# A long convolution's first transform of the input in four 64x64 matmul tiles

## The diff under test

The 98 rows are put in order of even and odd, at partitions 0 to 48 and 64 to 112 (113 partitions, those between zero). For an input chunk each of the four matmuls becomes eight: two blocks of 64 columns of the data as weights, the real and the imaginary part of the table's first 49 columns, and the even and the odd rows, each at its own corner of the array. Even rows go to one PSUM bank and odd rows to another, with results eight elements apart. ScalarE copies the odd rows' bank to SBUF twice, once with its sign turned; DVE adds the even rows' bank to both in one operation of 784 elements. Filter chunks keep their matmuls, over 113 rows. The order of the chunks is four of the filter and eight of the input, four times; x and v are loaded for two chunks at once, in two halves.

```diff
+ROWS = 64 + HALF_R
+ROW_AT = np.concatenate([np.arange(HALF_R), 64 + np.arange(HALF_R)])
...
-    v_slots = carve(V_SLOTS, CH, P)[:R]
+    x_slots = gt_words.rearrange("p (b c n) -> p b c n", b=X_SLOTS, c=CH)
+    v_slots = carve(V_SLOTS, CH, P)
+    x_pairs, v_pairs = (m.rearrange("p (a b) c n -> p a (b c) n", b=2) for m in (x_slots, v_slots))
     stage_1_end = taken[0]
-    pos_sb = a_u[:, :HID * R]
+    pos_sb = a_u[:, :HID * ROWS]
+    FIRST_R = 9
+    odd_sb = h_words.rearrange("p h n -> p (h n)")[:, FIRST_R * CH * P:FIRST_R * CH * P + 4 * 8 * HALF_R].rearrange(
+        "p (s a w) -> p s a w", s=2, a=2)
...
-    order = "u" + "ruuru" * 8 + "u" * 7
-    chunks = [(kind, order[:n].count(kind)) for n, kind in enumerate(order)]
+    order = ("r" * 4 + "u" * 8) * 4
+    chunks = [(kind, (order[:n].count(kind) + (FIRST_R if kind == "r" else 0)) % (R_CHUNKS if kind == "r" else U_CHUNKS))
+              for n, kind in enumerate(order)]
...
-        def load_chunk(j):
-            at = slice(CH * j, CH * (j + 1))
-            if j >= X_SLOTS:
-                sp.wait_ge(spec_done, place["u", j - X_SLOTS] + 1)
-            sp.dma_start(x_slots[:, j % X_SLOTS], ap["x_seq"][:, at, :]).then_inc(x_loaded[j % X_SLOTS], 16)
-            wait(sp, u_ready, j - V_SLOTS + 1)
-            sp.dma_start(v_slots[:, j % V_SLOTS], ap["v_seq"][:, at, :]).then_inc(v_loaded[j % V_SLOTS], 16)
+        def load_pair(i):
+            at, x, v = slice(2 * CH * i, 2 * CH * (i + 1)), i % (X_SLOTS // 2), i % (V_SLOTS // 2)
+            if 2 * i >= X_SLOTS:
+                sp.wait_ge(spec_done, place["u", 2 * i - X_SLOTS + 1] + 1)
+            for odd in range(2):
+                rows, own = slice(HALF_R * odd, HALF_R * (odd + 1)), slice(64 * odd, 64 * odd + HALF_R)
+                sp.dma_start(x_pairs[own, x], ap["x_seq"][rows, at, :]).then_inc(x_loaded[x], 16)
+            wait(sp, u_ready, 2 * i - V_SLOTS + 2)
+            for odd in range(2):
+                rows, own = slice(HALF_R * odd, HALF_R * (odd + 1)), slice(64 * odd, 64 * odd + HALF_R)
+                sp.dma_start(v_pairs[own, v], ap["v_seq"][rows, at, :]).then_inc(v_loaded[v], 16)
...
-        step = HID // POS * R
+        step = HID // POS * ROWS
         for i in range(POS):
             at = slice(i * step, (i + 1) * step)
             sp.dma_start(pos_sb[:, at], ap["pos_t"][:, at]).then_inc(pos_loaded[i], 16)
-        for j in range(U_CHUNKS):
-            load_chunk(j)
+        sp.wait_ge(slots_cleared, 2)
+        for i in range(U_CHUNKS // 2):
+            load_pair(i)
...
-            x = x_slots[:, j % X_SLOTS]
-            pool.wait_ge(x_loaded[j % X_SLOTS], 16 * (j // X_SLOTS + 1))
-            pool.wait_ge(v_loaded[j % V_SLOTS], 16 * (j // V_SLOTS + 1))
-            nc.gpsimd.tensor_tensor(x, x, v_slots[:, j % V_SLOTS], ALU.mult).then_inc(u_ready, 1)
+            x = x_slots[:ROWS, j % X_SLOTS]
+            if j % 2 == 0:
+                pool.wait_ge(x_loaded[j % X_SLOTS // 2], 32 * (j // X_SLOTS + 1))
+                pool.wait_ge(v_loaded[j % V_SLOTS // 2], 32 * (j // V_SLOTS + 1))
+            nc.gpsimd.tensor_tensor(x, x, v_slots[:ROWS, j % V_SLOTS], ALU.mult).then_inc(u_ready, 1)
...
-                at = slice((8 * i + n) * R, (8 * i + n + 1) * R)
-                last = nc.tensor.matmul(two_banks(i % 4)[:R, n * P:(n + 1) * P], pos_sb[:, at], w1_sb,
+                at = slice((8 * i + n) * ROWS, (8 * i + n + 1) * ROWS)
+                last = nc.tensor.matmul(two_banks(i % 4)[:ROWS, n * P:(n + 1) * P], pos_sb[:, at], w1_sb,
...
-            for c in range(CH):
-                data = x_slots[:, j % X_SLOTS, c, :] if kind == "u" else h_sb[:, CH * j + c, :]
-                last = nc.tensor.matmul(two_banks(n % 3)[:, 256 * c:256 * c + 2 * R], data,
-                                        dft98_sb[:], start=True, stop=True)
+                for c in range(CH):
+                    for blk in range(NB):
+                        last = by_quarters(n, x_slots[:, j % X_SLOTS, c], c, blk)
+            else:
+                for c in range(CH):
+                    last = nc.tensor.matmul(two_banks(n % 3)[:, 256 * c:256 * c + 2 * R], h_sb[:, CH * j + c, :],
+                                            dft98_sb[:], start=True, stop=True)
             last.then_inc(spec_done, 1)
+
+        def by_quarters(n, data, c, blk):
+            first = CH * blk + c
+            for part in range(2):
+                for odd in range(2):
+                    rows = slice(64 * odd, 64 * odd + HALF_R)
+                    last = nc.tensor.matmul(ps[HALF[part], 2 * (n % 3) + odd, first:first + 8 * HALF_R - 7:8],
+                                            data[rows, N1 * blk:N1 * (blk + 1)], dft98_sb[rows, R * part:R * part + HALF_R],
+                                            start=True, stop=True, tile_position=(64 * odd, N1 * part))
+            return last
...
-            for part in range(2):
-                src, dst = stage1_part(n, 0, part)
-                last = nc.scalar.copy(dst, src)
+            if kind == "r":
+                for part in range(2):
+                    src, dst = stage1_part(n, j, 0, part)
+                    last = nc.scalar.copy(dst, src)
+            else:
+                if j >= 2:
+                    act.wait_ge(copied_1, place["u", j - 2] + 1)
+                odd_half = ps[:, 2 * (n % 3) + 1, :8 * HALF_R]
+                nc.scalar.copy(odd_sb[:, j % 2, 0], odd_half)
+                last = nc.scalar.activation(odd_sb[:, j % 2, 1], odd_half, ACT.Copy, scale=-1.0)
...
+        def add_odd_rows(n, j):
+            out = a_u_out[:, :, :, CH * j:CH * (j + 1)].rearrange("p (a k) b c -> p a k b c", a=2)
+            even = ps[:, 2 * (n % 3), :8 * HALF_R].rearrange("p (k b c) -> p k b c", c=CH, b=NB)
+            odd = odd_sb[:, j % 2].rearrange("p a (k b c) -> p a k b c", c=CH, b=NB)
+            nc.vector.tensor_tensor(out, even.unsqueeze(1).to_broadcast([P, 2, HALF_R, NB, CH]), odd, ALU.add
+                                    ).then_inc(copied_1, 1)
+
+        nc.vector.memset(x_slots[32:64], 0.0).then_inc(slots_cleared, 1)
+        nc.vector.memset(v_slots[32:64], 0.0).then_inc(slots_cleared, 1)
         for i in range(MLP_FILLS):
             window_fill(i)
         for n, (kind, j) in enumerate(chunks):
-            dve.wait_ge(spec_done, n + 1)
+            dve.wait_ge(copied_0, n + 1)
             if kind == "r":
-                dve.wait_ge(copied_0, n + 1)
                 add_shifted_block(n, j)
             else:
-                for part in range(2):
-                    src, dst = stage1_part(n, 1, part)
-                    last = nc.vector.tensor_copy(dst, src)
-                last.then_inc(copied_1, 1)
+                add_odd_rows(n, j)
...
+def spread_rows(m):
+    spread = np.zeros((ROWS, *m.shape[1:]), m.dtype)
+    spread[ROW_AT] = m[ROW_ORDER]
+    return spread
...
-    x_seq, v_seq = (m.transpose(1, 3, 0, 2).reshape(R, P, P) for m in (xp, vp))
-    pos_t = pp.transpose(0, 3, 2, 1).reshape(2 * pos_emb.shape[1], N // 2)
+    x_seq, v_seq = (m.transpose(1, 3, 0, 2).reshape(R, P, P)[ROW_ORDER] for m in (xp, vp))
+    pos_t = spread_rows(pp.transpose(1, 0, 3, 2).reshape(R, -1)).T.reshape(2 * pos_emb.shape[1], N1 * ROWS)
```

More of the change, by code:

```diff
@@ L536, in long_convolution @@
     w1_and_window, w2_sb = carve(2 * P), carve(2 * P)
-    w1_sb, window_sb = w1_and_window[:, :P], w1_and_window[:R, P:]
-    dft98_sb = carve(2 * R)[:R]
+    w1_sb, window_sb = w1_and_window[:, :P], w1_and_window[:ROWS, P:]
+    dft98_sb = carve(2 * R)[:ROWS]
     shared = taken[0]
     CH, X_SLOTS, V_SLOTS = 4, 8, 4
-    h_sb = carve(HID, P)[:R]
+    h_words = carve(HID, P)
+    h_sb = h_words[:ROWS]
     gt_words = gt[:].rearrange("p h b n w -> p (h b n w)")
-    x_slots = gt_words.rearrange("p (b c n) -> p b c n", b=X_SLOTS, c=CH)[:R]
-    v_slots = carve(V_SLOTS, CH, P)[:R]
+    x_slots = gt_words.rearrange("p (b c n) -> p b c n", b=X_SLOTS, c=CH)
+    v_slots = carve(V_SLOTS, CH, P)
+    x_pairs, v_pairs = (m.rearrange("p (a b) c n -> p a (b c) n", b=2) for m in (x_slots, v_slots))
     stage_1_end = taken[0]
-    pos_sb = a_u[:, :HID * R]
+    pos_sb = a_u[:, :HID * ROWS]
+    FIRST_R = 9
+    odd_sb = h_words.rearrange("p h n -> p (h n)")[:, FIRST_R * CH * P:FIRST_R * CH * P + 4 * 8 * HALF_R].rearrange(
+        "p (s a w) -> p s a w", s=2, a=2)
     taken[0] = shared
@@ L553, in long_convolution @@
     filt = carve(2, 2, 4 * P)
-    assert taken[0] <= shared + HID * P
+    assert taken[0] <= shared + FIRST_R * CH * P
     SUMS = 3
@@ L602, in long_convolution @@
     R_CHUNKS, U_CHUNKS = HID // CH, P // CH
-    order = "u" + "ruuru" * 8 + "u" * 7
-    chunks = [(kind, order[:n].count(kind)) for n, kind in enumerate(order)]
+    order = ("r" * 4 + "u" * 8) * 4
+    chunks = [(kind, (order[:n].count(kind) + (FIRST_R if kind == "r" else 0)) % (R_CHUNKS if kind == "r" else U_CHUNKS))
+              for n, kind in enumerate(order)]
```

(29 more changed lines are left out.)

## The program it belongs to

```python
def reference(x, v, pos_emb, w1, w2, moe_w_in, moe_w_out, moe2_w_in, moe2_w_out, moe2_alpha):
    # x, v: (1, 12480, 128); pos_emb: (12480, 64)
    h = (np.maximum(pos_emb @ w1, 0.0) @ w2) * np.exp(-0.01 * pos)[:, None]
    L = 2 * S
    y = np.fft.irfft(np.fft.rfft(x * v, n=L, axis=1) * np.fft.rfft(h, n=L, axis=0), n=L, axis=1)[:, :S, :]
    x = (x * y).reshape(S, 128)
    r = np.maximum(x @ moe_w_in, 0.0)                     # 128 -> 2048
    x = (r * r) @ moe_w_out                               # 2048 -> 128
    h = x @ moe2_w_in
    return (np.maximum(h, 0.0) + moe2_alpha * np.minimum(h, 0.0)) @ moe2_w_out
```

## The kernel as it stood

| | us |
|---|---|
| Time, median of 3 runs | 1364.1 (1361.94 to 1364.37) |
| The profiled execution | 1361.73, span 1359.6 |
| TensorE matmul busy | 1351.2 (99% of the span) |
| DVE busy | 1125.2 (83%) |
| ScalarE busy | 1128.3 (83%) |
| GpSimd busy | 180.1 (13%) |
| First to last first-transform matmul starts | 18.9 to 85.6 |
| Granted TensorE clock in every slice | 0.9 or more of full speed |

### Its profile

One profiled execution on the slowest core, in us unless ns is written; L12 is line 12 of the kernel. 1 busy time (PEld: TensorE's weight loads), 2 busy tenths in 40 slices (PEclk: granted clock), 3 DMA queues, 4 the chain that ended last, 5 costly groups with the idle time before them and its releaser, 6 DMA issues.

```text
span 1359.6 us, 20841 instructions
## 1 busy us (share of the span) xinstructions
PE 1351.2 (99%) x7391; PEld 1135.4 (84%) x7391; DVE 1125.2 (83%) x1409; ACT 1128.3 (83%) x1513; POOL 180.1 (13%) x200
## 2 busy tenths in 40 slices
PE   9999999999999999999999999999999999999999
PEld 8988888888888888888888888888888888888887
DVE  6889899568798879888888878887888878887888
ACT  3678888368888888888888888888888888888887
POOL 4547888310000000000000000000000000000000
PEclk9999999999999999999999999999999999999999
DMA  8548996620000000000000000000000000000000
GB/s 270 175 127 255 283 292 219 197 73 29 24 10 31 33 24 9 8 9 1 8 8 9 8 0 8 8 8 1 8 8 8 8 0 9 8 8 0 8 9 15
DMA packets 53551, 75.42 MB, mean 55 GB/s; under 512 B 5317, under 2 KB 37547, under 8 KB 53467
## 3 DMA queue, kind: packets, MB, share of 16 engines
q1 hardware_dynamic: 52299, 73.45, 17.0%
q10 hardware_dynamic: 1104, 0.73, 0.2%
q0 software_dynamic: 64, 0.07, 0.0%
HBM read 54.93 MB, written 19.23 MB: 55 GB/s over the span
## 4 chain that ended last, share of the span: by engine, by line
PE 95%; DVE 2%; ACT 1%; DMA 1%; issue 1%; POOL 0%; SPq 0%; ACTq 0%; DVEq 0%
PE ps L215 13%; PE ps L230 13%; PE ps L216 13%; PE ps L217 13%; PE ps L231 13%; PE ps L232 13%; PE ps L843 5%; PE ps L882 4%; PE ps L858 3%; PE ps L935 3%; PE ps L866 2%; PE ps L851 1%; PE ps L826 1%; DVE stage L431 0%; DVE g_lo L445 0%
## 5 line engine op out<-in xcount | busy, mean ns | idle before, releaser
L445 DVE TENSOR_TENSOR g_lo<-stage,g_hi 128x1024 fp32r<-128x1024 f32 (+2 forms) x196 | 234.8, 1198 | 150.1 <-ACT g_hi L340 149.5
L230 PE MATMUL ps<-g_hi,w_hi 128*128 128x512 f32 (+2 forms) x800 | 308.9, 386 | 1.1 <-DVE x_lo L421 0.7
L215 PE MATMUL ps<-x_hi,w_hi 128*128 128x512 f32 (+2 forms) x800 | 309.9, 387 | 0.0
L216 PE MATMUL ps<-x_hi,w_lo 128*128 128x512 f32 (+2 forms) x800 | 307.3, 384 | 0.0
L217 PE MATMUL ps<-x_lo,w_hi 128*128 128x512 f32 (+2 forms) x800 | 307.2, 384 | 0.0
L231 PE MATMUL ps<-g_hi,w_lo 128*128 128x512 f32 (+2 forms) x800 | 307.1, 384 | 0.0
L232 PE MATMUL ps<-g_lo,w_hi 128*128 128x512 f32 (+2 forms) x800 | 307.1, 384 | 0.0
L350 ACT ACTIVATE relu<-ps 128x1024 f32<-128x1024 f32 (+2 forms) x200 | 201.6, 1008 | 95.4 <-PE ps L217 93.0
L431 DVE SCALAR_TENSOR_TENSOR stage<-stage,alpha_sb 128x512 f32<-128x512 f32 (+2 forms) x400 | 276.5, 733 | 0.3
L383 ACT ACTIVATE stage<-ps,sign_sb 128x512 f32<-128x512 f32 (+2 forms) x400 | 250.8, 673 | 1.3 <-PE ps L217 0.3
L480 DVE TENSOR_TENSOR g_lo<-g,g_hi 128x1024 fp32r<-128x1024 f32 (+2 forms) x200 | 239.3, 1197 | 12.4 <-ACT g_hi L371 12.2
(11 more groups left out here) (71 smaller groups left out, 1277.6 us busy)
## 6 DMA issues: line engine op xcount, KB each, us to landing
g_dram<-work SPq DMA_DIRECT2D x48, 256.0 KB, 3.8
work<-dft_back SPq DMA_DIRECT2D x66, 128.0 KB, 3.8
gt<-g_dram SPq DMA_DIRECT2D x10, 784.0 KB
gt<-x_seq SPq DMA_DIRECT2D x32, 196.0 KB
work<-v_seq SPq DMA_DIRECT2D x32, 196.0 KB
work<-dft_forward SPq DMA_DIRECT2D x49, 128.0 KB, 3.7
x<-x_gate SPq DMA_DIRECT2D x16, 390.0 KB, 4.8
out_t<-x SPq DMA_DIRECT2D x23, 256.0 KB, 2.0
```

Source lines behind the costliest of these rows:

```text
L215: nc.tensor.matmul(into[:, c, :t], w_hi[k][:, at], x_hi[layer][:, :t], start=True, stop=False)
L216: nc.tensor.matmul(into[:, c, :t], w_lo[k][:, at], x_hi[layer][:, :t], start=False, stop=False)
L230: nc.tensor.matmul(acc[layer][:, :t], w_hi[k][:, at], hi[:, c], start=first, stop=False)
L445: nc.vector.tensor_tensor(lo[:, :, :t], g2[at][:, :, :t], hi[:, :, :t].bitcast(FP32), ALU.subtract).then_inc(g2_lo_ready, 1)
```

## Expected

TensorE was taken to bound the work up to 86 us; input chunks at about 1.25 instead of 1.45 us save 32 x 0.2 = 6.4 us, less about 1.5 us, net 5: 1359 us, range 1352 to 1386.

## On the chip

The kernel now needs 2.4% more time.

The changed kernel takes 1396.9 us (median of 4 runs, 1394.17 to 1398.64) against 1364.23 us for the kernel before on the same chip: a ratio of 1.0242, 95% interval 1.0222 to 1.0261. It is 32.7 us slower. The profiled execution has a span of 1394.8 us.

The account below looks back on a forecast made before the run.

Parts of the forecast that it names:

- The cost of a chunk in four tiles: TensorE, input chunk of the first transform: 64 overlapping passes of 49 columns take 1.2 us, against 1.45 us before.
- The sum of 784 elements on DVE: DVE, per input chunk: one sum replaces two copies and takes about 0.97 us.
- ScalarE's two copies: ScalarE, per input chunk: still copies 392 elements twice, 0.96 us.
- The 75 ns for a pass with its weight load: TensorE, input chunk: a 49-column pass of 45 ns takes some 75 with its load, about 19 over four tiles.
- The rival: TensorE, input chunks: tiles sharing rows don't overlap, a chunk takes 2.3 us, the kernel about 1390; chance of slower 0.34.
- all that stood against the gain: First transform: 15% more filter positions, cleared slots, whole-array/tiled switches and waits for loads in bursts of eight, about 1.5 us.
- The forecast of 5 us less: Whole kernel: 6.4 us saved on 32 input chunks, less about 1.5 us of costs, net 5 us less.

Follow-up runs that it names:

- run 127: Not a follow-up run: in "could run 127 recorded passes" run is a verb, and 127 counts the passes after which an instruction packet is gone.

## Looking back

### Why the prediction was wrong

The change made the first transform's arithmetic cheaper, as forecast, and the kernel 32.7 us slower (1396.9 against 1364.23 us), because it brought two supplies below the pace of the work: TensorE's instructions, of which an input chunk now needs eight times as many, and the data, by transfers of 49 rows. With one of them taken away most of the loss stays: 1392.1 us with loads and tables of 128 rows, 1383.67 us with whole-array matmuls; with both changes the kernel took 1364.22 us. The one that TensorE waited for in the changed kernel was the instructions, 23.2 us; the loads stood behind them as a second limit.

- **The cost of a chunk in four tiles: right.** From the pace of matmuls that alternate between row halves, 1.2 us of TensorE was forecast for a chunk; it was 1.22 us (39.2 us busy for 32). The sum of 784 elements on DVE was forecast at 0.97 us and took 0.974; ScalarE's two copies at 0.96 and took 0.99. The 75 ns for a pass with its weight load, for which no row was given, came out at 73 (128 passes in 2.33 us, over four tiles).
- **The rival was the wrong one.** A slow ending of 1390 us was named for the case that tiles sharing rows don't overlap. The time came out near it, but they do overlap: 128 passes, two chunks, ran in 2.33 us and not in 4.6. A time near a rival's number doesn't show its mechanism.
- **The step that failed: all that stood against the gain, waits for loads in bursts of eight, filter rows, slots and switches, was put at about 1.5 us.** TensorE was idle 23.3 us ahead of the four-tile passes and 3.9 us before the table of the first transform. The number of instructions was not in the sum at all, and for the loads it priced their coming in bursts, but not that transfers of 49 rows run at 174 GB/s. Nor did it price the clock, which had been 1.00.
- **Transfers of 49 rows.** The kernel before with nothing changed but each load made as two of 49 rows took 1380.6 us instead of 1362.8, at a flat DMA share of 0.46 and 174 GB/s; as two of 96 and 2 rows it took 1362.5 us. It is the row count and not the number of transfers. The Trainium skill, page "DMA: Bandwidth & Descriptors", section on why a DMA increments its semaphore by 16, says that a transfer runs on the largest number of engines up to 16 that divides the slowest dimension of both its sides. Worked out from that, an estimate, it makes 14 for 98 rows, 7 for 49, 16 for 96, 1 for 113. The trace agrees in the ratio: 0.46 with 49 rows, and 0.91 with 98 while they ran without a break (18 to 30 us of the kernel before), each a little above 7/16 and 14/16. The single engine for the 113-row tables is not shown directly; padded to 128 rows the table landed in 5.0 us instead of 22.45, TensorE's wait for it (3.9 us in the changed kernel, 2.2 with 128-row loads) went, and the time fell by 4 us (1396.05 to 1392.1, runs that overlap).
- **The main cause, instructions.** 32 matmuls are 64 recorded passes of two instructions each. The instruction queue brings packets of 16 KB, some 254 instructions, and TensorE paused after 127 passes again and again, in the middle of chunks. Each time it went on 1.2 to 1.5 us behind the end of a packet. The longest pause, 4.65 us before 46.49 us, ended 4.6 us after GpSimd had the data ready. With nearly all loads left out, and 4 GB/s on all queues, groups of 127 passes that ran in 2.1 us still began 3.5 to 4.0 us apart (1380.2 us). With the same loads, order and sums but 8 matmuls of 98 columns in two row halves, a quarter of the instructions, the time fell from 1392.1 to 1362.3 us; with the same number of instructions and twice the columns it did not rise (1386.8 us). So for this stage the price of a chunk is not its 1.2 us in the array but 64/127 of a packet: an estimate of 1.75 to 2.0 us from the 3.5 to 4.0 us, and more beside traffic. The Trainium skill, page "Runtime: NRT & Kernel Launch", section Instruction fetch mechanics, gives blocks of 16 KiB with 256 instructions, fetched while the current one runs, and calls the cost mostly hidden. The size agrees; that it is hidden does not hold here, and the measurement decides.
- **A third cost is the clock.** TensorE had been busy without a break at 2.4 GHz. With four-tile passes of 49 columns the granted clock fell to a mean of 0.57 to 0.91 in most stretches of this stage, and 32 filter passes took some 7.6 instead of 5.6 us. When the loads alone were mended (1396.05 us), issue waits fell from 23.2 to 12.8 us, while the four-tile passes were busy 48.4 us instead of 39.2: nothing was gained. The lower clock doesn't follow from the pauses alone: with twice the columns and the same waits (11.3 us, 11.4 with 49 columns) the clock stayed at 0.91 to 1.00. What sets it is open.
- **The costs don't add up.** 17.8 us for the loads alone and 27.9 us for the four-tile chunks alone make 45.7, and together they cost 32.7. A pause for one is also time in which the other catches up; that this is the whole reason is argued, not shown.
- **What the gain would have been.** Had both supplies held, the start of the second transform would have moved 4 us ahead, by the run in row halves, and even there no gain shows at the end (1362.28 against 1362.5 us, ratio 0.9985 to 1.0018, so at most 2 us). 1.9 us of the 4.2 were left at the second transform's end. Some went at its start, where the clock was 0.50 from 80 to 85 us; the rest was not tried. The forecast of 5 us less assumed that a gain in the first transform reaches the end.

What stays open: why TensorE goes on only 1.2 to 1.5 us behind a packet and the next packet starts only 1.1 us or more after that, what lowers the clock, and how the change's 32.7 us split exactly between the causes.

### What to carry to other kernels

Before splitting matmuls into tiles, count instructions: here most stretches in which TensorE could run 127 recorded passes in less than about 3.5 us were paced by the instruction queue, which shows as "issue" waits at a fixed number of passes and in places where the program has no wait. When a layout changes the row count of a load, look at how the DMA share stands, flat or in peaks, and prefer 96 or 128 rows, padded or split off, to odd halves. And when two supplies are suspected, take away each alone and both together: alone, 128-row loads gave 1, loads and tables of 128 rows 5 and whole-array matmuls 13 us of 33 here, and the last two together all but 1.7.

### What the runs showed of the hardware

- Instructions come to TensorE in packets of 16 KB. In bursts of four-tile passes its groups of 127 began 3.4 to 4.1 us apart without other traffic (most loads left out) and 3.7 to 6.7 us apart beside loads (changed kernel); 127 four-tile passes need only 2.1 us. TensorE went on 1.2 to 1.5 us behind the end of a packet.
- Two transfers of 49 rows stay at 174 GB/s and a DMA share of 0.46; loads of 98 rows ran at 274 GB/s and 0.91 from 18 to 30 us, and 96 and 2 rows reach 303 GB/s in places.
- Small matmuls in four tiles overlap well: a pass of 49 columns with its weight load takes 2.33 us / 128 = 18 ns in the mean, 1.17 us for the 64 of a chunk.
- The same 128 filter passes took 28.5 us at a mean clock of 0.66 to 0.89 and 22.7 us at 0.91 to 1.00, with 11.4 and 11.3 us of issue waits; the first kernel's four-tile passes move 49 columns, the second's 98.
